# Loading an MoE layer's first weights during attention: 30 paced pieces issued by ScalarE in place of 15 halves in the sync engine's queue

## Chip, cores and metric

One NeuronCore of one Trainium2 chip runs the whole kernel. The metric is the device time of one execution in microseconds (us), the lower the better. The engines are TensorE (PE), VectorE (DVE), ScalarE (ACT), GpSimd (POOL) and the sync engine (SP). Each issues its own instructions in order; SP does nothing but issue DMAs.

## What is computed

Three layers follow one another, all in float32: linear attention with decay, a soft mixture of experts, and a sparse mixture with noisy top-2 gates.

```python
# attention: B, H, S, D = 4, 8, 768, 64
for t in range(S):
    state = gamma * state + outer(k[t], v[t])
    y[t] = scale * q[t] @ state
x = y as (3072, 512)
# soft MoE: E = 8 experts, 4 slots each, w1 (8, 512, 1024), w2 (8, 1024, 512)
logits = x @ phi
d = softmax(logits over tokens); slot_input = d.T @ x
slot_out[e] = relu(slot_input[e] @ w1[e]) @ w2[e]
x = softmax(logits over slots) @ slot_out
# sparse MoE: gates from x @ w_gate + softplus(x @ w_noise) * noise, top 2 of 8
out[token] += weight * (relu(x[token] @ w1b[e]) @ w2b[e])
```

## The kernel before

The attention runs over 24 chunks of 128 tokens (`NT` = 24, four batches of `NC` = 6). Chunk g needs two loads of 512 KB each: `load_kv(g)` (turned k, and v; a ring of 3 buffers) and `load_qk(g)` (turned q, and k by token; a ring of 4). A load waits until the chunk that used its buffer before is consumed: kv for the scores of chunk g - 3 and the decayed v, qk for the update of chunk g - 4. Both therefore become free at the end of PE's step g - 4 and are wanted when step g - 1 begins.

PE's order is written out by hand (`sequence_products`, line 768). Step t does the scores of chunk t + 1 (L655), the logit parts (L669) and the turned x (L695) of chunk t - 1, the logit rows of t - 2 (L684), the outputs of chunk t (L709, L719) and the state update (L730); after every few chunks come products of a softmax group (L751, L764). Before the first L669, in step 1, PE waits for `phi_full` and `ident_full`. DVE masks scores and keeps x, POOL decays v from chunk 2 on. ACT copies each chunk's results out of PSUM in `keep_chunk(t)` (L1047, L1055), with `keep_logits`, and takes the exponents of a group in `exp_slots`; its loop over t is at line 1070.

SP's queue is one order of issue. At the start: chunk 0 in quarters, constants, chunks 1 and 2, phi, ident, chunk 3. Then the loop at line 456: for each g from 3 to 23 `load_qk(g)`, `load_kv(g)`, and behind them as many halves of w1a as a running count asks for, `more = (g - 2) * (2 * E - 1) // (NT - 3)`. w1a is the first weight of the soft MoE, 8 experts of 2 MB in `w1a_home`; 7 experts and the first half of the eighth (`late_w1a`, its own buffer) are loaded so, as 15 halves of 1 MB (L450, L453), each counting 16 on the semaphore `w1a_early`. None of their homes is in use by the attention, so they wait for nothing themselves; they stand in SP's order. The other half of the eighth expert (L518) and w2a (L497 to L505) come after the attention, behind waits for PE's progress, then w1b (L511, L515) and w2b.

PE first reads w1a in the product at L839, after the attention and its softmax sums, where it waits for `w1a_early` to be full (line 828).

Of the kernel before, what the change touches and what calls it, by code (L numbers as in the profile page):

```python
# [15 lines left out]
def build_program(nc, chunks, phi, w1a, w2a, w_gate, w_noise, noise, w1b, w2b, consts, out, dims):  # L16
# [3 lines left out]
    NT = B * NC  # L20
    DM = H * D
    DC = DM // P
    E = w1a.shape[0]
# [33 lines left out]
    with ExitStack() as ctx:  # L57
        def sb(name, shape, dt):
            return ctx.enter_context(nc.sbuf_tensor(name, shape, dt))

        def sem(name):
            return ctx.enter_context(nc.semaphore(name))
# [4 lines left out]

        UNIT = DC * F
        LATE = UNIT // 2
        w_region = sb("w_region", [P, 8 * UNIT], F32)  # L70
        sw_region = sb("sw_region", [P, UNIT], F32)
        s_region = sb("s_region", [P, 2 * UNIT], F32)
        r_region = sb("r_region", [P, 3840], F32)
        late_w1a = sb("late_w1a", [P, LATE + 2 * DM], F32)

# [3 lines left out]
        def work_tile(r, n):  # L79
            used[r] += n  # L80
            assert used[r] <= UNIT
            return work[r][:, used[r] - n:used[r]]

        kv_in = [work_tile(0, 2 * DM) for _ in range(KV_DEPTH - 1)] + [late_w1a[:, LATE:LATE + 2 * DM]]
        qk_in = [work_tile(r, 2 * DM) for r in (0, 0, 1, 1)]
# [19 lines left out]
        def x_home(t):  # L105

            return x_last if t == NT - 1 else x_ring[(t - GROUPS[-1][0]) % len(x_ring)]
# [3 lines left out]
        def unit(u):  # L111
            return (s_region if u >= 8 else w_region)[:, u % 8 * UNIT:(u % 8 + 1) * UNIT]

        w1a_home = [unit(u) for u in (4, 5, 6, 0, 8, 1, 2, 3)]
# [45 lines left out]
        at = [UNIT]  # L160
# [73 lines left out]
        ahead = r_region[:, 3264:3264 + E * E].rearrange("p (e f) -> p e f", e=E)  # L234
# [19 lines left out]
        kv_full = [sem(f"kv_full{i}") for i in range(KV_DEPTH)]  # L254
# [24 lines left out]
        w1a_early = sem("w1a_early")  # L279
# [100 lines left out]
        def wait_consumed(engine, b, c):  # L380

            if c < 0:
                b, c = b - 1, c + NC
            if c == NC - 1:
                engine.wait_ge(x_t_ready, b * NC + NC)
            else:
                engine.wait_ge(update_done, b * (NC - 1) + c + 1)
# [5 lines left out]
        def group_ending(t):  # L393

            return [g for g in range(NG - 1) if GROUPS[g][1] == t]
# [20 lines left out]
        def _(sp):  # L416
# [4 lines left out]
            def load_kv(g):  # L421
                if g >= KV_DEPTH:

                    sp.wait_ge(scores_ready, g - KV_DEPTH + 1)
                    sp.wait_ge(v_decayed, g - KV_DEPTH + 1)
                load_words(kv_in[g % KV_DEPTH], g, 0, kv_full[g % KV_DEPTH])

            def load_qk(g):
                if g >= QK_DEPTH:
                    wait_consumed(sp, (g - QK_DEPTH) // NC, (g - QK_DEPTH) % NC)  # L430
                load_words(qk_in[g % QK_DEPTH], g, 2 * DM, qk_full[g % QK_DEPTH])
# [11 lines left out]
            sp.dma_start(phi_sb[:, :, :], phi.rearrange("(c p) s -> p c s", p=P)).then_inc(phi_full, 16)  # L443
            sp.dma_start(ident_stack[:, :], consts[:, ident_at:ident_at + P + SL]).then_inc(ident_full, 16)

            HALF = UNIT // 2

            def w1a_half(e, half):
                words = slice(half * HALF, (half + 1) * HALF)
                sp.dma_start(w1a_home[e][:, words], w1a[e, :, words]).then_inc(w1a_early, 16)  # L450

            def late_w1a_words(first, last):
                sp.dma_start(late_w1a[:, first:last], w1a[E - 1, :, first:last]).then_inc(w1a_early, 16)  # L453

            ahead = 0
            for g in range(3, NT):
                load_qk(g)
                load_kv(g)
                more = (g - 2) * (2 * E - 1) // (NT - 3)
                for half in range(ahead, more):  # L460
                    if half < 2 * (E - 1):
                        w1a_half(half // 2, half % 2)
                    else:
                        late_w1a_words(0, LATE)
                ahead = more
                if g == NC:
                    sp.dma_start(gates[:, :, 0:E], w_gate.rearrange("(c p) e -> p c e", p=P)).then_inc(small_full, 16)
                    sp.dma_start(gates[:, :, E:2 * E], w_noise.rearrange("(c p) e -> p c e", p=P)).then_inc(small_full, 16)
            assert ahead == 2 * E - 1

            def load_w2b(o):

# [22 lines left out]
            def load_w2a_words(e, first, last):  # L495
                words = slice(first, last)
                sp.dma_start(w2a_home[e][:, words], w2a[e, :, words]).then_inc(w2a_full[e], 16)  # L497

            def load_w2a(e):

                sp.wait_ge(ring_used, (None, None, 1, 2, 3, 5, 7, 8)[e])
                if e == E - 1:
                    sp.dma_start(w2a_home[e][:, LATE:UNIT], w2a[e, :, LATE:UNIT]).then_inc(w2a_last_full, 16)
                else:
# [12 lines left out]
            wait_consumed(sp, B - 1, NC - 3)  # L517
            sp.dma_start(w1a_home[E - 1][:, LATE:UNIT], w1a[E - 1, :, LATE:UNIT]).then_inc(w1a_last_full, 16)  # L518
            sp.wait_ge(scores_ready, NT)
            sp.wait_ge(v_decayed, NT)  # L520
            load_w2a_words(E - 1, 0, LATE)
            sp.dma_start(noise_t, noise[:, :, :]).then_inc(noise_full, 16)
# [120 lines left out]
        def _(pe):  # L643
# [179 lines left out]
            for d in range(DC):  # L823
                last = nc.tensor.transpose(bank[4][:, d * P:(d + 1) * P], slot_acc[:, d * P:(d + 1) * P], ident[:, :])
            last.then_inc(slot_in_turned, 1)
            pe.wait_ge(slot_in_ready, 1)
            pe.wait_ge(den_kept, NG)
            pe.wait_ge(w1a_early, 16 * (2 * E - 1))

            for e in range(E):  # L830
                w = w1a_home[e].rearrange("p (c f) -> p c f", c=DC)
# [2 lines left out]
                for d in range(DC):  # L834
                    if e == E - 1:
                        w = (late_w1a[:, 0:LATE] if (d + 1) * F <= LATE else w1a_home[e]).rearrange("p (c f) -> p c f", f=F)
                    at = e * DC * SL + d * SL
                    for j in range(REP):
                        last = nc.tensor.matmul(bank[5][j * SL:(j + 1) * SL, 0:F // REP], in_blocks[:, at:at + SL],  # L839
                                                w[:, d, j * F // REP:(j + 1) * F // REP],  # L840
                                                start=(e == 0 and d == 0), stop=(e == E - 1 and d == DC - 1))
# [7 lines left out]
            for n in range(F // REP // P):  # L849
                last = nc.tensor.transpose(bank[4][:, n * P:(n + 1) * P], h1_4[:, n * P:(n + 1) * P], ident[:, :])  # L850
            last.then_inc(h1_turned, 1)
            pe.wait_ge(h1_ready, 1)
            for e in range(E):
                w = w2a_home[e].rearrange("p (c m) -> p c m", c=FC)
                pe.wait_ge(w2a_full[e], 32 if e < 2 else 16)
                for f in range(FC):
                    if e == E - 1 and (f + 1) * DM > LATE:
                        pe.wait_ge(w2a_last_full, 16)
                    at = e * FC * SL + f * SL
                    for j in range(REP):  # L860
                        last = nc.tensor.matmul(bank[5][j * SL:(j + 1) * SL, 0:P], h1_blocks[:, at:at + SL],  # L861
                                                w[:, f, j * P:(j + 1) * P],
                                                start=(e == 0 and f == 0), stop=(e == E - 1 and f == FC - 1))
                last.then_inc(ring_used, 1)
                if e == 2:
                    pe.wait_ge(c_ready, 1)
                    for i in range(NT // REP):
                        last = nc.tensor.transpose(bank[2 + i // 4][:, i % 4 * P:(i % 4 + 1) * P],
                                                   c_prob[:, i * REP:(i + 1) * REP, :].rearrange("p t s -> p (t s)"),
                                                   ident[:, :])  # L870
# [7 lines left out]
            for d in range(DC):  # L878
                last = nc.tensor.matmul(bank[6][:, 256:256 + 2 * E], slot_out_t[:, d, :, :].rearrange("p r s -> p (r s)"),
                                        gates[:, d, :], start=(d == 0), stop=(d == DC - 1))  # L880
# [3 lines left out]
            for i in range(NT // REP):  # L884
                last = nc.tensor.matmul(bank[7][:, i * REP * 2 * E:(i + 1) * REP * 2 * E], c_t[:, i, :],
                                        g_diag[:, :, :].rearrange("p r e -> p (r e)"), start=True, stop=True)
# [148 lines left out]

        @block.scalar
        def _(act):
            def keep_logits(t):
                act.wait_ge(logits_done, t + 1)
                nc.scalar.activation(logits[:, t, :], rows_at, ACT.Copy).then_inc(logits_kept, 1)  # L1040

            def keep_chunk(t):
                act.wait_ge(parts_done, t + 1)
                if t > 1:

                    act.wait_ge(logits_done, t - 1)
                nc.scalar.activation(logit_parts[t % 2], parts_at, ACT.Copy).then_inc(parts_kept, 1)  # L1047
                for n in range(NG - 2):
                    if GROUPS[n][0] == t - len(x_ring):

                        act.wait_ge(slot_in_done, n + 1)
                if t == NT - 1:
                    keep_logits(t - 1)
                act.wait_ge(x_turned, t + 1)
                nc.scalar.activation(x_home(t), bank[T_X][:, :], ACT.Copy).then_inc(x_kept, 1)  # L1055
                if 0 < t < NT - 1:
                    keep_logits(t - 1)
# [8 lines left out]
            def keep_den(g):  # L1066
                act.wait_ge(den_done, g + 1)
                nc.scalar.activation(den_part[:, g, :], den_at, ACT.Copy).then_inc(den_kept, 1)

            for t in range(NT):  # L1070
                keep_chunk(t)
                for g in group_ending(t - 2):
                    exp_slots(g)
                    if g < NG - 2:
                        keep_den(g)
# [665 lines left out]
```

## Time and profile before

| what | value |
|---|---|
| median of 3 runs | 548.78 us (547.09 to 551.18) |
| the profiled execution's own time | 547.3 us |
| its span | 545.6 us |
| mean granted TensorE clock | 0.969 |
| PE busy | 496.7 us, 91% of the span |
| ACT busy | 185.3 us, 34% |
| SP's queue (q1) | 92.89 MB, 44.0% of 16 engines' span |

The span goes from the first to the last instruction; the time also holds what lies around it. Times of events below are counted from the span's start. PE, PEld (weight loads), DVE, ACT and POOL are the engines; SPq is SP's stream of DMA issues. A name such as w_region<-chunks gives destination and source. L1223 is a line of the kernel. In brackets behind a row stands the idle time ahead of it and what ended it.

### The profile page before, as it was taken

The numbers are of one execution on the slowest core, as the hardware profiler recorded it, in microseconds if no ns is written. First come the engines' busy times: TensorE is split into PE (matmuls) and PEld (weight loads), VectorE is DVE, ScalarE is ACT, GpSimd is POOL, SyncE is SP. The second block draws the span as 40 slices with busy tenths as digits, with TensorE's granted clock in tenths as the row PEclk, the third lists the DMA queues.
The fourth block names the chain that finished last, engine by engine and source line by source line (L and its number), as shares of the span: only waits on it lengthen the run. The fifth ranks groups of instructions, "written<-read, shape, count | busy, mean of one in ns | idle before, by whom it ended". The sixth has DMA issues, their size and how long they took to land.

```text
span 545.6 us, 13537 instructions
## 1 busy us (share of the span) xinstructions
PE 496.7 (91%) x4845; PEld 294.6 (54%) x4846; DVE 277.1 (51%) x449; ACT 185.3 (34%) x345; POOL 257.9 (47%) x216
## 2 busy tenths in 40 slices
PE   4898989997977568799999999999999999999995
PEld 4686777873476344345545455454554545545452
DVE  1775757565411698573564645454646242332422
ACT  0121222222000835773645544536352222322210
POOL 1222221212000016455686868686887766656543
PEclk9999999998997688899999999999999999999998
DMA  7999999988999999415554452123232343333410
GB/s 274 358 353 417 373 379 389 336 337 305 420 424 426 403 414 380 165 51 193 188 191 136 125 179 55 30 52 52 36 59 43 47 57 44 47 50 41 55 24 1
DMA packets 32358, 107.91 MB, mean 198 GB/s; under 512 B 11567, under 2 KB 12831, under 8 KB 27840
## 3 DMA queue, kind: packets, MB, share of 16 engines
q1 hardware_dynamic: 18144, 92.89, 44.0%
q0 software_dynamic: 14176, 14.49, 14.7%
q8 instruction: 26, 0.43, 0.3%
q14 instruction: 12, 0.10, 0.1%
HBM read 93.87 MB, written 29.43 MB: 226 GB/s over the span
## 4 chain that ended last, share of the span: by engine, by line
PE 81%; DMA 7%; DVE 6%; issue 3%; ACT 1%; POOL 1%; SPq 0%; DVEq 0%; POOLq 0%
PE ps L988 51%; PE ps L971 5%; PE ps L655 4%; PE ps L719 4%; DMA late_w1a<-chunks 3%; PE ps L861 3%; PE ps L839 3%; DMA w_region<-chunks 3%; PE ps L695 2%; PE ps L709 2%; PE ps L730 1%; PE ps L669 1%; DMA rec_region<-records,idx 1%; PE ps L751 1%; PE ps L922 1%
## 5 line engine op out<-in xcount | busy, mean ns | idle before, releaser
L988 PE MATMUL ps<-w_region,s_region 128*128 (+1 forms) x1320 | 294.9, 380 | 1.1 <-ACT s_region L1177 1.1
L988 PEld LDWEIGHTS ps<-w_region,s_region 128*128 128x128 f16 x1320 | 127.1, 98 | 144.8 <-issue 2.6
L1607 DVE SCALAR_TENSOR_TENSOR s_region<-ps,s_region 128x1024 f16<-128x1024 f32 x55 | 67.4, 1225 | 147.0 <-ACT s_region L1177 147.0
L1177 ACT ACTIVATE s_region<-ps 128x1024 f16<-128x1024 f32 x55 | 56.3, 1024 | 182.3 <-PE ps L971 182.3
L606 POOL DMA_INDIRECT out<-s_region,rec_region x41 | 55.8, 1361 | 52.7 <-DVE s_region L1636 49.9
L612 POOL DMA_INDIRECT out<-s_region,rec_region x42 | 67.9, 1616 | 15.1 <-issue 12.2
L600 POOL DMA_INDIRECT rec_region<-records,idx x55 | 62.0, 1127 | 24.8 <-issue 16.5
L546 POOL TENSOR_TENSOR s_region<-w_region,s_region 128x512 f32<-128x512 f32 x14 | 14.8, 1058 | 51.4 <-PE ps L730 26.7
L971 PEld LDWEIGHTS ps<-s_region,sw_region 128*128 (+1 forms) x440 | 29.7, 99 | 15.7 <-issue 3.0
L1636 DVE TENSOR_SCALAR s_region<-ps,rec_region,y_scale 128x512 f32<-128x512 f32 x42 | 33.8, 805 | 6.5 <-PE ps L988 4.6
L971 PE MATMUL ps<-s_region,sw_region 128*128 128x128 f16 x440 | 34.5, 222 | 1.9 <-ACT sw_region L1130 1.9
L1047 ACT ACTIVATE s_region<-ps 128x128 f32<-128x128 f32 x24 | 6.7, 278 | 83.8 <-PE ps L669 83.8
L1408 DVE SCALAR_TENSOR_TENSOR w_region<-w_region,w2b_scale 128x2048 f16<-128x2048 f32 x14 | 32.6, 2342 | 0.0
L1230 DVE TENSOR_TENSOR sw_region<-ps,s_region 128x512 f32<-128x512 f32 x24 | 16.6, 691 | 24.7 <-PE ps L719 24.7
L576 POOL PARTITION_ALL_REDUCE w2b_sum<-w2b_sum x8 | 3.2, 400 | 53.2 <-ACT w_region L1108 52.7
L1090 ACT ACTIVATE w_region<-w_region,w2b_scale 128x2048 f16<-128x2048 f32 x14 | 27.8, 2001 | 0.7 <-DVE w2b_scale L1402 0.7
L606 POOL DMA_INDIRECT out<-r_region,rec_region x13 | 18.1, 1393 | 17.5 <-DVE r_region L1636 16.7
L1108 ACT ACTIVATE r_region<-w_region 128x2048 f16<-128x2048 f32 x12 | 23.0, 1915 | 0.0
L612 POOL DMA_INDIRECT out<-r_region,rec_region x13 | 20.7, 1591 | 4.4 <-issue 3.4
L546 POOL TENSOR_TENSOR s_region<-late_w1a,s_region 128x512 f32<-128x512 f32 x8 | 8.3, 1042 | 28.5 <-PE ps L730 14.0
L1223 DVE TENSOR_TENSOR sw_region<-ps,s_region 128x512 f32<-128x512 f32 x24 | 15.4, 683 | 12.4 <-PE ps L655 12.4
L1223 DVE TENSOR_TENSOR s_region<-ps,s_region 128x512 f32<-128x512 f32 x24 | 15.3, 677 | 6.6 <-PE ps L655 6.6
(248 smaller groups left out, 568.8 us busy)
## 6 DMA issues: line engine op xcount, KB each, us to landing
w_region<-moe_w SPq DMA_DIRECT2D x11, 2048.0 KB, 8.6
w_region<-moe_w SPq DMA_DIRECT2D x15, 1024.0 KB, 9.8
w_region<-chunks SPq DMA_DIRECT2D x26, 512.0 KB, 7.3
w_region<-moe_w SPq DMA_DIRECT2D x24, 512.0 KB, 17.2
s_region<-moe_w SPq DMA_DIRECT2D x4, 2048.0 KB, 15.1
sw_region<-chunks SPq DMA_DIRECT2D x12, 512.0 KB, 7.7
late_w1a<-chunks SPq DMA_DIRECT2D x8, 512.0 KB, 8.6
s_region<-moe_w SPq DMA_DIRECT2D x2, 1024.0 KB, 10.9
```

Of the source, the lines that this page charges most:

```text
L546: nc.gpsimd.tensor_tensor(v_dec[c % 2].rearrange("p (h d) -> p h d", h=H), v_in[r].rearrange("p (h d) -> p h d", h=H), v_dec_by.unsqueeze( ...
L600: nc.gpsimd.indirect_dma_start(rec_i[:, i * RW:(i + 1) * RW], None, records[:, :], bass.IndirectOffsetOnAxis(ap=idx[:, i:i + 1], axis=0), ...
L606: nc.gpsimd.indirect_dma_start(out[:, :], bass.IndirectOffsetOnAxis(ap=rec_i[:, i * RW + SL + 1:i * RW + SL + 2], axis=0), y_sb[i % DEPTH] ...
L612: nc.gpsimd.indirect_dma_start(out[:, :], bass.IndirectOffsetOnAxis(ap=rec_i[:, i * RW + SL + 2:i * RW + SL + 3], axis=0), y_sb[i % DEPTH] ...
L971: last = nc.tensor.matmul(bank[2 + 2 * r + f // 4][:, f % 4 * P:(f % 4 + 1) * P], sw_parts[:, bass.ds(e, 1), f * P:(f + 1) * P].rearrange( ...
L988: last = nc.tensor.matmul(bank[6 + r], h[:, r, f, :], w2b_parts[:, bass.ds(o, 1), part, f, :].rearrange("p e m -> p (e m)"), start=(first ...
L1090: nc.scalar.activation(w2b_parts[:, e, 0, chunks, :], w2b_in[e].rearrange("p (c m) -> p c m", c=FC)[:, chunks, :], ACT.Copy, scale=w2b_sca ...
L1177: nc.scalar.activation(h_hi[:, r, :, :].rearrange("p c t -> p (c t)").rearrange("p (a n) -> p a n", a=2), ps[:, 2 + 2 * r:4 + 2 * r, :], A ...
L1223: last = nc.vector.tensor_tensor(probs[c % 2][:, i, :, :], bank[SC[c % 2][i]][:, :].rearrange("p (n t) -> p n t", n=NP), causal[:, :].unsq ...
L1408: last = nc.vector.scalar_tensor_tensor(out=w2b_parts[:, e, 1, chunks, :], in0=w2b_in[e].rearrange("p (c m) -> p c m", c=FC)[:, chunks, :] ...
L1607: nc.vector.scalar_tensor_tensor(out=h_lo[:, r, :, :].rearrange("p c t -> p (c t)").rearrange("p (a n) -> p a n", a=2), in0=ps[:, 2 + 2 * ...
L1636: nc.vector.tensor_scalar(y_sb[r], bank[6 + u % 2], rec[:, bass.ds(i * RW + SL, 1)], y_scale[:, bass.ds(o, 1)], ALU.mult, ALU.mult).then_i ...
```

## The change

The halves of w1a leave SP's loop. ACT issues w1a instead, in 30 pieces of 512 KB (`PIECE`, a quarter of an expert). It waits for `kv_full[0]` and issues 4 pieces; then, before it copies chunk t, it issues as many as bring the count to `4 + (t + 1) * 26 // 20`, capped at 30. So one more goes out before chunk 0, then one or two per chunk, the last before chunk 19. PE waits for 30 pieces in place of 15 halves. The total of bytes and their homes are as before.

```diff
+        PIECE = UNIT // 4
+        W1A_PIECES = ((E - 1) * UNIT + LATE) // PIECE
+        W1A_FIRST = 4
...
-            ahead = 0
             for g in range(3, NT):
                 load_qk(g)
                 load_kv(g)
-                more = (g - 2) * (2 * E - 1) // (NT - 3)
-                for half in range(ahead, more):
-                    if half < 2 * (E - 1):
-                        w1a_half(half // 2, half % 2)
-                    else:
-                        late_w1a_words(0, LATE)
-                ahead = more
...
-            pe.wait_ge(w1a_early, 16 * (2 * E - 1))
+            pe.wait_ge(w1a_early, 16 * W1A_PIECES)
...
+            def load_w1a(n):
+                e, at = n * PIECE // UNIT, n * PIECE % UNIT
+                home = late_w1a if e == E - 1 else w1a_home[e]
+                act.dma_start(home[:, at:at + PIECE], w1a[e, :, at:at + PIECE]).then_inc(w1a_early, 16)
...
+            act.wait_ge(kv_full[0], 16)
+            for n in range(W1A_FIRST):
+                load_w1a(n)
+            loaded = W1A_FIRST
             for t in range(NT):
+                more = min(W1A_PIECES, W1A_FIRST + (t + 1) * (W1A_PIECES - W1A_FIRST) // (NT - 4))
+                for n in range(loaded, more):
+                    load_w1a(n)
+                loaded = more
                 keep_chunk(t)
```

## Rows read from the trace of the kernel before

**Rows 1.** The page's chain that ended last, by engine.
```profile
PE 81%; DMA 7%; DVE 6%; issue 3%; ACT 1%; POOL 1%; SPq 0%; DVEq 0%; POOLq 0%
```

**Rows 2.** Busy time by stretch: busy us per engine, granted clock, DMA share, GB/s.
```profile
0.00:10.00 10.00, 2.69 (x22) 2.41 (x25) 1.91 (x4) 1.28 (x1) 0.78 (x9) 1.00 0.68 227
10.00:20.00 10.00, 8.47 (x127) 7.40 (x124) 4.69 (x9) 0.88 (x2) 2.96 (x10) 1.00 1.01 366
...
40.00:50.00 10.00, 8.80 (x156) 7.02 (x150) 5.86 (x12) 1.84 (x8) 2.08 (x2) 1.00 1.02 420
...
200.00:210.00 10.00, 7.49 (x108) 5.79 (x112) 8.57 (x21) 5.36 (x13) 2.15 (x2) 0.83 1.02 413
```

**Rows 3.** Waits of PE, 5.5 to 125 us: us in total, times, longest.
```profile
PE ps L655 <- DMA w_region<-chunks: 8.1, 4, 5.2
...
PE ps L655 <- DMA late_w1a<-chunks: 1.5, 4, 0.5
```

**Rows 4.** PE in order of time, 12 to 30 us.
```profile
14.16 1.16 PE L655 MATMUL ps<-sw_region,late_w1a 64*128 64x128 f32 x16 [0.20 <-DMA late_w1a<-chunks]
16.64 0.43 PE L669 MATMUL ps<-sw_region,s_region 128*32 128x128 f32 x8 [1.32 <-DVE sw_region L1230]
...
19.67 1.16 PE L655 MATMUL ps<-sw_region,w_region 64*128 64x128 f32 x16
...
24.75 1.16 PE L655 MATMUL ps<-w_region 64*128 64x128 f32 x16 [0.74 <-issue]
```

**Rows 5.** SP's issues in order of time: start, duration, line, tile.
```profile
2.19 1.85 SPq L418 DMA_DIRECT2D w_region<-chunks  x4
...
5.27 0.54 SPq L418 DMA_DIRECT2D late_w1a<-chunks  x1
...
6.50 0.76 SPq L444 DMA_DIRECT2D ident_stack<-consts  x1
...
9.42 6.88 SPq L418 DMA_DIRECT2D w_region<-chunks  x3
...
30.83 0.46 SPq L450 DMA_DIRECT2D w_region<-moe_w  x1
...
38.97 0.46 SPq L450 DMA_DIRECT2D w_region<-moe_w  x1
```

**Rows 6.** Chain that ended last, in order of time: start, us, what.
```profile
41.60 11.40 DMA w_region<-chunks
53.05 1.16 PE ps L655 x16
```

**Rows 7.** Lines L450 and L515 (ns min/median/max); ACT's wait for L669.
```profile
L450 SPq DMA_DIRECT2D w_region<-moe_w x12: 422/434/610, 16.3 to 101.6; - x12
...
L515 SPq DMA_DIRECT2D w_region<-moe_w x20: 328/432/6496, 167.6 to 197.3; - x20
...
ACT s_region L1047 <- PE ps L669: 83.8, 24, 15.0
```

**Rows 8.** DMA issues near 2.2, 5.3, 6.5 and 9.4 us: us to landing.
```profile
w_region<-chunks SPq DMA_DIRECT2D x1, 256.0 KB, 5.3
...
late_w1a<-chunks SPq DMA_DIRECT2D x1, 512.0 KB, 8.8
...
ident_stack<-consts SPq DMA_DIRECT2D x1, 80.0 KB, 8.1
...
w_region<-chunks SPq DMA_DIRECT2D x1, 512.0 KB, 7.7
```

**Rows 9.** L515's times to landing, and the records' write beside it.
```profile
DMA to landing us min/median/max: 9.3/19.2/23.2
...
records<-rec_region POOLq DMA_DIRECT2D x1, 840.0 KB, 8.3
```

**Rows 10.** PE alone by stretch: busy us, granted clock, DMA share, GB/s.
```profile
129.60:133.00 3.40, 1.52 (x24) 1.00 0.87 323
133.00:136.40 3.40, 3.40 (x37) 0.50 1.07 405
```

More of the change, by code:

```diff
@@ L444, in _ @@
             sp.dma_start(ident_stack[:, :], consts[:, ident_at:ident_at + P + SL]).then_inc(ident_full, 16)
[L446 to L453, printed above, removed]
-            ahead = 0
             for g in range(3, NT):
@@ L468, in _ @@
                     sp.dma_start(gates[:, :, E:2 * E], w_noise.rearrange("(c p) e -> p c e", p=P)).then_inc(small_full, 16)
-            assert ahead == 2 * E - 1
             def load_w2b(o):
```

## The prediction

> **What bounds the kernel now.** I read the shares first, then the table of stretches, then who made TensorE wait, then the sync engine's issues with their times to landing. By the page's chain [rows 1] the end hangs by 81% on PE and by 7% on DMA, so transfers can hold up little of the whole. The change touches the first 120 us. There both are nearly full [rows 2]: in 10 to 20 us PE is busy 8.47 us and the DMA share is 1.01, in 40 to 50 us 8.80 us and 1.02. The price of the transfers stands in one view, TensorE's waits after its first load [rows 3]: L655, the scores of the next chunk, waited for w_region chunks 8.1 us in 4 times, the longest 5.2 us, and for late_w1a chunks 1.5 us in 4 times. The 5.2 us is the very first load, which no edit touches. That leaves 8.1 - 5.2 + 1.5 = 4.4 us in seven waits, of which 0.2 us is chunk 2's [rows 4]. So late chunks cost 4.2 us after the start.
>
> Why they are late: SP's queue holds w1a's halves (1 MB) between the chunks' halves (512 KB). By the code's rule, (g - 2) * 15 // 21, they come after chunks 7, 8 and 9 in three successive steps; the first is issued at 30.83 and the third at 38.97 us [rows 5]. Such a step moves 2.10 MB, at 0.415 MB per us (420 and 413 GB/s in the full stretches of [rows 2]) 5.1 us, against a step of 4.3 us (scores at 19.67 and 24.75 us, less the 0.74 us in front of the latter, [rows 4]). The chunk half issued at 41.60 us then took 11.4 us, and the scores that wanted it started at 53.05 us, as it landed [rows 6]. Its time from issue to need is two steps and a little, some 9.5 us at the kernel's pace without waits.
>
> **Part 1, moved: w1a leaves SP's queue.** The bytes stay: 15 halves of 1 MB become 30 pieces of 512 KB. After the start a step has 2 chunk pieces and 1.3 of w1a (26 pieces over 20 steps). At 0.524 MB / 0.415 = 1.26 us each that is 3.3 x 1.26 = 4.2 us, where the old rule gave 3.43 piece-lengths on average and 4 in its bursts. The new pairs are at least three steps apart. I take the 4.2 us of waits as removed; bounds 0 and -4.2. What is late after that is Part 4.
>
> **Part 2, added: 30 issues on ACT.** Issuing a w1a half took SP 0.42 to 0.61 us, median 0.43 [rows 7]. 30 x 0.43 = 13 us, at most two ahead of one keep_chunk: 0.9 us. ACT waited 83.8 us in 24 times for L669, the longest 15.0 us before the first [rows 7]; (83.8 - 15.0) / 23 = 3.0 us a step cover the 0.9 us. Behind the issues on ACT stand keep_chunk, keep_logits and the exponents, and PE waits for those; the cost is 0 while no issue blocks. One can block: the longest issue of L515 took 6.5 us [rows 7], with some nine loads outstanding. ACT has five outstanding at the start, when it has nothing else to do until 17 us, and later one or two. I take 0; the upper bound is one block less its cover, 6.5 - 3.0 = +3.5 us; below 0 nothing, since ACT is given only more to do. PE wants all of w1a only behind the attention, and the last piece is issued before chunk 19 is copied.
>
> **Part 3, added: five pieces at the very start.** This weighs most. ACT waits for kv_full[0], which lands at 2.19 + 5.3 = 7.5 us [rows 5, 8], issues four pieces, and then the fifth, which stands before keep_chunk(0) and its wait. All are issued by 7.5 + 5 x 0.43 = 9.7 us. At that time SP's own loads are backlogged, and PE lives on them: chunk 2's first half lands at 5.27 + 8.8 = 14.1 us, ident at 6.50 + 8.1 = 14.6 us, chunk 3's at 9.42 + 7.7 = 17.1 us [rows 5, 8], with the DMA share at 1.01 [rows 2]. There is no room: five pieces are 5 x 1.26 = 6.3 us of transfer. Before the change the first of w1a was issued at 16.3 us [rows 7], behind all of these.
>
> How much of the 6.3 us gets ahead of which load depends on how two queues share the engines. The trace has one place with two queues busy: GpSimd's write of the records landed in 8.3 us while SP's w1b pieces around it took up to 23.2 us [rows 9]. So the second queue did not stand behind the first's backlog, it was served beside it, and the rate was 413 GB/s in that stretch [rows 2]. With equal shares ACT's pieces move from some 2 us after their issue, 9.3 us, and what SP has still to move then takes double until they are through. For ident 14.6 - 9.3 = 5.3 us of transfers remain, so it lands between 14.6 + 5.3 = 19.9 us (equal bytes) and 14.6 + 6.3 = 20.9 us (equal turns: ident's and phi's small packets each alternate with a large one). PE waits for phi_full and ident_full before the first L669, which ran at 16.64 us [rows 4]: it moves to 20.0 to 21.0 us, by 3.4 to 4.4. Chunk 2's scores (14.16 us) move to 18 to 19 us and are the earlier of the two. Chunk 3 lands at 17.1 + 6.3 = 23.4 us and is wanted at 19.67 + 3.4 to 4.4 = 23.1 to 24.1 us. So the start shifts by 3.7 to 4.4 us; I take +4.1. As bounds I keep 0 (ACT's pieces yield) and +6.3 (all of them ahead of all that PE wants).
>
> The clock comes on top. In 129.60 to 133.00 us PE was busy 1.52 of 3.40 us; in the next 3.40 us the granted clock was 0.50, with PE busy throughout [rows 10]. In the shifted start PE has 1.16 us of scores between 14 and 20 us and nothing else, so I expect the lower level (1.2 GHz) in the first steps after it. 3.40 us at half speed do 1.7 us less work: taken +1.7, bounds 0 and +3.4 (two such stretches).
>
> The Trainium skill, "TensorE: Matmul & The Clock Gate" (HAM oscillation), warns that matmul groups separated by waits for DMA fall back to the slow clock. It speaks against this change, and the rows at 129.60 us agree in direction; the sum by it would be the one below.
>
> **Part 4: what is late next.** Demand is 4.2 us of transfers in a step of 4.3 us, 4.5 us with the softmax groups' work: the queues fill 93 to 98%. A chunk's two halves beside two pieces need about 2 + 4 x 1.26 + 1 = 8 us from issue to landing, against 9.5. It fits barely: +0.5 us taken, bounds 0 and +4.2 (as many waits as before). Behind the attention nothing gains: w2a's loads wait for PE's own progress, and that part moves as a block with the attention's end.
>
> **The sum.** +4.1 (start) + 1.7 (clock) - 4.2 (waits gone) + 0.5 (waits new) + 0 (ACT) = +2.1 us. On the profiled execution's own 547.3 us that is 549.4. That execution lies 1.5 us below the median of the three runs, 548.78, from which it is 550.9. Between the two, nearer the median, I say 550.5 us.
>
> **Rivals.**
> A, faster. The second queue gets only what the first leaves, or its service comes later than I think; the start costs nothing and the waits go: -4.2 + 0.5 = -3.7, 545.1 us. For it: the DMA share is only 0.68 in the first 10 us [rows 2]. Against: it is 1.01 in the next ten. It decides if ident still lands by 16 us.
> B, no change. The transfers bound as a whole, and how they are ordered gives and takes the same: 548.8 us; or the start shifts and the clock stays up, +0.4: 549.2. For it: the share of 1.01 and 1.02. Against: PE waited for chunks [rows 3] while w1a, which it wants only behind the attention, was moved ahead of them.
> The Trainium skill, "DMA: Bandwidth & Descriptors" (Issuing engines are not separate DMA queues), says that issuing on several engines saves only issue time, as all run on the same 16 engines. By it alone the time is B's 548.8. The 413 GB/s beside 420 with one queue agree as to the rate; on the order no run here speaks yet.
> C, slower. With equal shares a step with two w1a pieces has 4 x 1.26 = 5.0 us of transfers, 0.7 over a step; the pacing makes six such steps. Once chunks land later than the 9.5 us, each costs PE its excess: 6 x 0.7 = 4.2 in place of 0.5, and the sum is 2.1 + 3.7 = +5.8: 554.6 us. For it: 93 to 98%, and 11.4 us seen. Against: single steps recover where three in a row did not.
> D, slower. An issue blocks ACT: 550.9 + 3.5 = 554.4 us. Against: never nine outstanding.
>
> **How the numbers follow.** Forecast 0.45, A 0.12, B 0.20, C 0.15, D 0.08. A measurement of this kernel tells about 1% from no change, 5.5 us: faster is below 543.3, slower above 554.3. A reaches below that only with luck: 0.04. Half or more of C and D, and the forecast's upper end (clock 3.4, start 6.3, waits kept), lie above: 0.19. The same: 0.77. The range, 545.0 to 555.5, goes from A to a little beyond C.
>
> **What would show it.** Right: PE waits 3 to 5 us for DMA between 14 and 22 us, ident takes 13 to 15 us to land in place of 8.1, the granted clock is 0.50 somewhere in 17 to 30 us, later waits for chunks are under 1 us in sum, and ACT's issues take 0.4 to 0.6 us. Wrong: no wait at the start (A); chunk waits of 0.5 us in many later steps (C); an ACT issue above 2 us with PE waiting for parts_kept (D). If the attention ends earlier than before, Part 3 is wrong.

## The result, and the profile after

The changed kernel takes 561.64 us (median of 4 runs, 557.81 to 564.81) against 549.56 us of the kernel before (4 runs): a ratio of 1.0234, 95% interval 1.0181 to 1.0288. It is slower by some 12 us; 550.5 us was forecast. The profiled execution took 558.9 us, 11.6 more than that of before; its span is 557.2 us. The interval is clear of no change, and it reaches both sides of 2%. PE's lines stand 15 lower in the changed kernel: L655 is now L640, L669 is L654, L684 is L669, L839 is L824. L418 is L421, and ACT's issues of w1a are L1026. All medians and ratios below are of fast runs; three slow ones (743.74 us in the change's second set, 558.76 in e3, 554.81 in e9) are not in them.

The chain that ended last, as in [rows 1]: the transfers' share rose from 7 to 8%, and phi now stands in it with 3% in the list by line.

```profile
PE 79%; DMA 8%; DVE 6%; issue 3%; SPq 1%; ACT 1%; POOL 1%; DVEq 0%; POOLq 0%
```

The table of stretches, to set beside [rows 2]:

```profile
0.00:10.00 10.00, 2.99 (x24) 2.71 (x27) 1.91 (x4) 0.90 (x1) 0.92 (x10) 1.00 0.71 234
10.00:20.00 10.00, 6.01 (x59) 5.31 (x56) 3.67 (x7) 0.38 (x1) 2.70 (x9) 1.00 1.05 408
...
40.00:50.00 10.00, 7.01 (x85) 5.76 (x83) 4.38 (x10) 1.91 (x6) 1.04 (x1) 0.83 0.97 389
```

Between 10 and 20 us PE is busy 6.01 us where it was 8.47, while the queues carry more (408 GB/s in place of 366): what they carry there is not what PE wants. A second hole lies at 40 to 50 us. TensorE's waits up to 125 us, beside [rows 3]:

```profile
PE ps L640 <- DMA w_region<-chunks: 10.6, 4, 5.0
PE ps L640 <- DMA late_w1a<-chunks: 3.8, 2, 3.1
PE ps L704 <- DVE s_region L1244: 2.1, 1, 2.1
PE ps L654 <- DMA s_region<-moe_phi: 1.8, 1, 1.8
```

Less the first load, waits for chunks went from 4.4 to 10.6 - 5.0 + 3.8 = 9.4 us, and a wait for phi is new. Where they lie shows in the order of time, beside [rows 4]; the last two rows are chunk 7, the rows before them the start:

```profile
17.02 2.08 PE L640 MATMUL ps<-sw_region,late_w1a 64*128 64x128 f32 x16 [3.09 <-DMA late_w1a<-chunks]
20.86 0.66 PE L654 MATMUL ps<-sw_region,s_region 128*32 128x128 f32 x8 [1.75 <-DMA s_region<-moe_phi]
21.45 1.12 PE L680 MATMUL ps<-ident_stack,sw_region 128*128 128x128 f32 x4
22.49 1.13 PE L694 MATMUL ps<-w_region,s_region 64*64 64x128 f32 x16
23.55 1.85 PE L704 MATMUL ps<-s_region 128*64 128x128 f32 x16
25.23 0.63 PE L715 MATMUL ps<-s_region,w_region 128*64 128x64 f32 x16
25.80 1.16 PE L640 MATMUL ps<-sw_region,w_region 64*128 64x128 f32 x16
...
45.70 2.08 PE L640 MATMUL ps<-sw_region,w_region 64*128 64x128 f32 x16 [2.99 <-DMA w_region<-chunks]
47.71 0.65 PE L654 MATMUL ps<-sw_region,s_region 128*32 128x128 f32 x8
```

The scores of chunk 2 wait until 17.02 us. The first L654 runs at 20.86 us, 4.22 later than at 16.64, and the scores of chunk 3 at 25.80, 6.13 later than at 19.67. The 1.9 us between the two shifts is the clock: until 25 us the products take 1.6 to 1.8 times as long as a step later (0.66 in place of 0.42, 2.08 in place of 1.16). After the wait at chunk 7 the same comes again, here with the clock on record:

```profile
45.60:49.00 3.40, 3.30 (x28) 0.50 1.00 404
```

The load that chunk 7 waited for, from the chain in order of time, beside [rows 6]:

```profile
34.88 10.78 DMA w_region<-chunks
...
45.70 2.08 PE ps L640 x16
```

It took 10.8 us to land, where the worst of before took 11.4; the evenly paced pieces have not brought it down. Times to landing of the start's loads, beside [rows 8] (chunk 2's half, phi, ident, chunk 3's half), each from the stretch in which it was issued:

```profile
late_w1a<-chunks SPq DMA_DIRECT2D x1, 512.0 KB, 11.6
...
s_region<-moe_phi SPq DMA_DIRECT2D x1, 64.0 KB, 14.6
...
ident_stack<-consts SPq DMA_DIRECT2D x1, 80.0 KB, 14.3
...
w_region<-chunks SPq DMA_DIRECT2D x1, 512.0 KB, 14.0
```

ACT's issues of w1a and its wait for the first product of a chunk's logits, beside [rows 7]:

```profile
L1026 ACTq DMA_DIRECT2D w_region<-moe_w x24: 334/335/687, 6.6 to 106.7; - x24
...
ACT s_region L1037 <- PE ps L654: 83.2, 24, 11.2
```

The w1b pieces, behind the attention, land some 1.7 us later than in [rows 9]; the records' write beside them is as it was:

```profile
DMA to landing us min/median/max: 6.3/20.9/24.9
...
records<-rec_region POOLq DMA_DIRECT2D x1, 840.0 KB, 7.9
```

The issues of w1a cost ACT a third of a microsecond each at the median, and it still waits 83.2 us for PE. They are not what costs.

The sum of the two profiles: the scores of chunk 3 are 6.1 us late, the scores of chunk 23 8.4 us (122.47 against 114.06), the first product with w1a 8.7 us (140.89 against 132.16), the end 11.6 us. So 6.1 us were lost at the start, 2.6 us in the rest of the attention, and 2.9 us behind it. The 2.6 us are a balance: after the start the waits for chunks are 2.1 us more than before, the products behind chunk 7's wait take 1.5 us more at the lower clock, and some short waits of before for other things are gone.

### The profile page after: what moved, and what is told of

Its sections match the earlier page's. It is cut to its first block, busy times and chain, and to the rows that moved or that the text cites. A ratio compares the mean times of both kernels' runs of the same rounds, so it can differ in the third digit from the quotient of the medians.

```text
span 557.2 us, 13552 instructions
## 1 busy us (share of the span) xinstructions
PE 501.3 (90%) x4845; PEld 298.7 (54%) x4846; DVE 276.1 (50%) x449; ACT 185.3 (33%) x345; POOL 257.5 (46%) x216
## 3 DMA queue, kind: packets, MB, share of 16 engines
q0 software_dynamic: 14176, 14.49, 14.6%
## 4 chain that ended last, share of the span: by engine, by line
PE 79%; DMA 8%; DVE 6%; issue 3%; SPq 1%; ACT 1%; POOL 1%; DVEq 0%; POOLq 0%
PE ps L973 51%; PE ps L956 5%; DMA w_region<-chunks 4%; PE ps L704 3%; PE ps L846 3%; PE ps L640 3%; PE ps L824 3%; DMA s_region<-moe_phi 3%; DMA late_w1a<-chunks 2%; PE ps L680 2%; PE ps L694 2%; PE ps L715 1%; PE ps L654 1%; PE ps L736 1%; SPq L421 1%
## 5 line engine op out<-in xcount | busy, mean ns | idle before, releaser
L531 POOL TENSOR_TENSOR s_region<-w_region,s_region 128x512 f32<-128x512 f32 x14 | 14.6, 1042 | 58.1 <-PE ps L715 35.7
L1037 ACT ACTIVATE s_region<-ps 128x128 f32<-128x128 f32 x24 | 6.7, 278 | 83.2 <-PE ps L654 83.2
L1406 DVE SCALAR_TENSOR_TENSOR w_region<-w_region,w2b_scale 128x2048 f16<-128x2048 f32 x14 | 32.6, 2341 | 0.0
## 6 DMA issues: line engine op xcount, KB each, us to landing
w_region<-moe_w SPq DMA_DIRECT2D x24, 512.0 KB, 20.9
```

Source lines behind the costliest of these rows:

```text
L1406: last = nc.vector.scalar_tensor_tensor(out=w2b_parts[:, e, 1, chunks, :], in0=w2b_in[e].rearrange("p (c m) -> p c m", c=FC)[:, chunks, :] ...
```

## The experiments

Theory 1, formed on these profiles: on each DMA engine the two queues take turns packet by packet. ACT's 4 KB packets therefore delay what SP has queued, most of all where SP's packets are small (phi, ident, gate weights). Theory 2: the transfers are simply too many for the attention, in whatever order. Each ratio is to runs of the kernel before made beside it; it can differ by 0.1 to 0.25% from the quotient of the medians given below. "Early" counts the pieces issued by 12 us.

| run | w1a issued by | pieces | early | gate weights | ratio to before, 95% |
|---|---|---|---|---|---|
| the change | ACT | 512 KB | 5 | in the attention | 1.0234 (1.0181 to 1.0288) |
| the change again | ACT | 512 KB | 5 | in the attention | 1.0184 (1.0121 to 1.0247) |
| e5 | ACT | 1 MB | 2 | in the attention | 1.0257 (1.0205 to 1.0310) |
| e2 | ACT | 512 KB | 5 | behind | 1.0196 (1.0138 to 1.0255) |
| e4 | ACT | 256 KB | 10 | in the attention | 1.0109 (1.0055 to 1.0163) |
| e1 | ACT | 512 KB | none | in the attention | 1.0076 (1.0039 to 1.0112) |
| e6 | ACT | 512 KB | none | behind | 1.0067 (1.0031 to 1.0103) |
| e9 | ACT | 256 KB | none | in the attention | 1.0011 (0.9974 to 1.0048) |
| e3 | SP | 512 KB | 4 before chunk 3, 1 behind | in the attention | 1.0043 (1.0009 to 1.0076) |
| e8 | SP | 512 KB | 1 behind chunk 3 | in the attention | 0.9985 (0.9956 to 1.0013) |
| e11 | SP | 512 KB | 2 behind chunk 3 | in the attention | 0.9949 (0.9927 to 0.9972) |
| e10 | SP | 512 KB | 1 behind chunk 3 | behind | 0.9945 (0.9926 to 0.9964) |
| e12 | SP | 512 KB | 2 behind chunk 3 | behind | 0.9941 (0.9914 to 0.9967) |

**e1: no early pieces.**

```diff
-            act.wait_ge(kv_full[0], 16)
-            for n in range(W1A_FIRST):
-                load_w1a(n)
-            loaded = W1A_FIRST
+            loaded = 0
             for t in range(NT):
-                more = min(W1A_PIECES, W1A_FIRST + (t + 1) * (W1A_PIECES - W1A_FIRST) // (NT - 4))
+                keep_chunk(t)
+                more = min(W1A_PIECES, (t + 1) * W1A_PIECES // (NT - 3))
                 for n in range(loaded, more):
                     load_w1a(n)
                 loaded = more
-                keep_chunk(t)
```

> The change, but ACT issues no piece before it has copied chunk 0; 30 pieces then go out behind the copies of chunks 0 to 20, 1.43 a chunk. Theory 1 (the two queues take turns packet by packet, so ACT's pieces delay what PE waits for at the start, and delay it most where SP's packets are small: phi, ident, the gate weights): phi is on time again, the first product of the logits (L654 of the changed kernel, 20.86 us there, 16.64 us before) is back at 16.5 to 17, no half clock at 20 to 25 us, 5.5 to 6 us less than the change; the wait of about 3 us at chunk 7, behind the gate weights, stays. In all about 555 us where the change has 561.6. Theory 2 (the transfers as a whole are too much and the attention ends when they end, whatever their order): the 6 us come back as later waits for chunks, and the time is that of the change within 2 us.

552.99 us, 8.7 below the change's 561.64 (4.8 below its second set of runs, 557.82), and still 4.2 above before. The start was back (scores of chunk 3 at 19.66 us). Theory 2 falls for the start: the time did not come back as waits. But the rest of the attention was no better than before; its waits for chunks, the first load not in them:

```profile
PE ps L640 <- DMA w_region<-chunks: 4.2, 4, 1.9
...
PE ps L640 <- DMA late_w1a<-chunks: 0.9, 2, 0.7
```

That is 5.1 us, where before had 4.4 and where I had forecast 0.5. The wait that I expected at chunk 7 stood at chunk 6 instead, 1.92 us. Here one piece is seen to overtake. Chunk 6's load was issued at 24.46 us and a piece on ACT at 26.21; their times to landing:

```profile
w_region<-chunks SPq DMA_DIRECT2D x1, 512.0 KB, 10.2
...
w_region<-moe_w ACTq DMA_DIRECT2D x1, 512.0 KB, 6.4
```

So the piece, issued 1.75 us later, landed 2.1 us earlier (32.6 against 34.7 us), and the scores of chunk 6 started at 34.72 us.

**e2: the gate weights behind the attention.**

```diff
-                if g == NC:
-                    sp.dma_start(gates[:, :, 0:E], ...)
-                    sp.dma_start(gates[:, :, E:2 * E], ...)
...
             sp.dma_start(noise_t, noise[:, :, :]).then_inc(noise_full, 16)
+            sp.dma_start(gates[:, :, 0:E], ...)
+            sp.dma_start(gates[:, :, E:2 * E], ...)
```

> The change, but the two loads of the gate weights (32-byte packets, 512 of them each) are issued behind the attention, after the noise. Theory 1 (turns packet by packet: each small packet of SP's lets a 4 KB packet of ACT's go first, so SP's chunks 7 and 8 stand behind gate weights and several pieces): the load of chunk 7's kv half takes 7 us in place of 10.8, the wait of 2.9 us at chunk 7 and the half clock after it go, 3.5 to 4.5 us less than the change; the start is as slow as in the change. Theory 2 (the total of the transfers): nothing changes by more than 1 us, the gate weights are 32 KB in all.

558.51 us, within a microsecond of the second set of runs of the change (557.82). A miss for that part of theory 1: the load of chunk 7 took 9.5 us (7 expected) and its scores waited 1.69 us; chunk 23's came at 123.02 us. The second profile of the change, with the gate weights in the attention, has nearly the same: 9.7 us and a wait of 1.85. So the gate weights are not what makes chunk 7 late, and the 10.8 us and 2.99 of the first profile are in part its own. The run has the start's clock on record, though, which the change's profile lacks:

```profile
16.00:20.00 4.00, 2.08 (x16) 0.50 1.05 392
20.00:25.80 5.80, 4.98 (x54) 0.50 1.03 405
26.00:30.00 4.00, 4.00 (x78) 1.00 0.66 225
```

PE works at 1.2 GHz until some 26 us, then at 2.4. The scores at 12.07 us had taken 1.23 us, near the full clock's 1.16; the lower level stands behind the wait of 3.33 us for chunk 2.

**e3: the change's pieces and pace, in SP's queue.**

```diff
+            for n in range(W1A_FIRST):
+                load_w1a(n)
+            loaded = W1A_FIRST
             for g in range(3, NT):
                 load_qk(g)
                 load_kv(g)
+                more = min(W1A_PIECES, W1A_FIRST + (g - 2) * (W1A_PIECES - W1A_FIRST) // (NT - 4))
+                for n in range(loaded, more):
+                    load_w1a(n)
+                loaded = more
```

> Pieces of 512 KB at the change's pace, but in SP's queue: 4 behind chunk 3's qk half, then behind each chunk's two loads as many as the change's rule gives. Same bytes, same order of size and nearly the same time of issue, one queue. Theory 1 (the second queue is what costs): phi and chunk 2 are as before, chunk 3 waits (its kv half lands at 17.1 + 5.0 = 22.1 us, wanted at 19.67, so 2.4 us, with at most one stretch of half clock, 0 to 1.7 us), the gate weights cost nothing, later waits are 0 to 3 us: 548 to 553 us. Theory 2 (the bytes at the start and the pace cost, whichever queue): 558 to 562, as the change.

Here `load_w1a` issues on SP. The first four do not stand behind chunk 3's qk half, as was meant, but before both of chunk 3's loads (issued from 7.38 us on), and the fifth behind them. 550.73 us, as theory 1 had it, and 10.9 and 7.1 below the change's two sets: same bytes, same pieces, nearly the same moments at the start (7.4 to 11.4 us, against 6.6 to 8.6), one queue. Chunk 3 paid for the early pieces:

```profile
23.58 2.08 PE L652 MATMUL ps<-sw_region,w_region 64*128 64x128 f32 x16 [3.80 <-DMA w_region<-chunks]
```

3.8 us where I expected 2.4 (its kv half landed at 23.5 us, not at 22.1), and the products behind it at the lower clock. After it all waits for chunks together were 9.9 - 5.7 (first load) - 3.8 = 0.4 us, and the longest time to landing of a chunk after 26 us was 8.6 us:

```profile
PE ps L652 <- DMA w_region<-chunks: 9.9, 3, 5.7
...
DMA to landing us min/median/max: 4.3/7.2/8.6
```

**e4: packets of 2 KB.**

```diff
-        PIECE = UNIT // 4
-        W1A_FIRST = 4
+        PIECE = UNIT // 8
+        W1A_FIRST = 8
```

> The change with pieces of 256 KB, 60 of them, 8 ahead and twice the count at each step: the same bytes at the same time, in packets of 2 KB in place of 4 KB. Theory 1 (turns packet by packet, not byte by byte): ACT's queue gets a third of the bytes while both are busy, not half. Chunk 2's kv half lands about 15.5 us in place of 17.0, phi at about 18 in place of 20.6 (its 32 packets per engine let 32 of 2 KB through, 2.6 to 3.2 us, not 5), and chunk 7's delay shrinks by a third or more. 3 to 5 us less than the change, unless the shorter packets themselves move slower. Rival (the engines share by bytes, or by whole loads): phi and chunk 2 land when they do in the change, and the time is the same or up to 3 us longer, from 60 issues in place of 30.

554.27 us, 7.4 and 3.6 below the change's two sets, with the same bytes. The ten early pieces go out from 7.0 to 11.5 us, the change's five from 6.6 to 8.6, but both queues are full from there on. Chunk 2's half and phi, issued at 5.11 and 6.08 us:

```profile
late_w1a<-chunks SPq DMA_DIRECT2D x1, 512.0 KB, 10.8
s_region<-moe_phi SPq DMA_DIRECT2D x1, 64.0 KB, 12.5
```

phi took 12.5 us in place of 14.6, chunk 2's half 10.8 in place of 11.6; its scores began at 15.92 us, not 17.02. Half the packet, fewer bytes ahead of the same SP packets: shares go by turns. The rival, shares by bytes, falls. The turns can also be counted. q1 is SP's queue, q10 ACT's; in each row stand packets, MB and share of the engines' time, first in the change from 16 to 18 us, then here from 14 to 16 us:

```profile
q10 hardware_dynamic: 210, 0.77, 95.8%
q1 hardware_dynamic: 207, 0.03, 9.0%
...
q10 hardware_dynamic: 352, 0.64, 86.2%
q1 hardware_dynamic: 348, 0.10, 21.4%
```

As many packets of either queue pass, whatever they carry: while phi's small packets pass one by one, w1a gets nearly all of the bytes. ACT issued 60 times, up to 1.44 us each, and this once reached PE: behind the issue at 72.84 us ACT was late, and PE waited 0.70 us for it (L704, at 74.71 us).

**e5: packets of 8 KB.**

```diff
-        PIECE = UNIT // 4
-        W1A_FIRST = 4
+        PIECE = UNIT // 2
+        W1A_FIRST = 2
```

> The change in pieces of 1 MB (8 KB packets), 2 ahead and none more before the copy of chunk 0: 2.1 MB early in place of 2.6 MB. Theory 1 (turns by packets): SP's packets ahead of chunk 2's last (about 29 per engine) let all 16 of ACT's 8 KB packets through, so chunk 2's kv half lands at about 14.1 + 5.0 = 19.1 us, later than the change's 17.0 although less is loaded early; phi lands within 1 us of it, earlier than the change's 20.6, since nothing is left to let through. Rival (shares by bytes): chunk 2's half lands at 17 us or earlier. Later two-to-one turns against the chunks: waits after chunk 4 of 6 us or more, time at or above the change's.

562.28 us. With 0.5 MB less loaded early, chunk 2's half landed later:

```profile
late_w1a<-chunks SPq DMA_DIRECT2D x1, 512.0 KB, 13.4
s_region<-moe_phi SPq DMA_DIRECT2D x1, 64.0 KB, 12.8
```

Its scores began at 18.87 us (expected 19.1 by turns, 17 or earlier by bytes), and phi landed with it, earlier than in the change. Both signs are what turns by packet give and nothing else that I had. The packets from 14 to 16 us:

```profile
q10 hardware_dynamic: 80, 0.54, 64.2%
q1 hardware_dynamic: 80, 0.31, 37.4%
```

The waits for chunks, the first load not in them, rose to 13.7 us.

**The change again.**

> The change itself, once more, beside the others. It asks how much of the 2.9 us that its first profile lost behind the attention (11.6 us in all, 8.7 at the attention's end) belongs to the change. If it belongs to it, the stretch from the first product with w1a to the end is again about 416 us, against 413.4 in the profile of before; if it is chance, it lies anywhere in 413.5 to 417, as in the four experiments so far (414.2, 415.6, 415.3, 416.7). The attention's end is 8 to 9.5 us late again, the time 560 to 562.

557.82 us, 8.8 above before (548.99). The attention's end was 8.5 us late again (140.62 against 132.16 us), but the rest took 554.2 - 140.62 = 413.6 us, against 413.4 before and 416.3 in the change's first profile:

```profile
140.57 0.04 issue
140.62 1.93 PE ps L824 x32
```

So the 2.9 us behind the attention are not the change's. That stretch takes 413.6 to 416.7 us in the profiles of the experiments, with w1a on either queue; the kernel before has one profile, and it is the shortest. Why it varies was not tried.

**e8: even pieces in SP's queue, one behind chunk 3's loads.** The kernel before, with one edit.

```diff
-                more = (g - 2) * (2 * E - 1) // (NT - 3)
-                for half in range(ahead, more):
-                    ...
+                more = (g - 2) * W1A_PIECES // (NT - 3)
+                for n in range(loaded, more):
+                    load_w1a(n)
```

> The kernel before with only its pieces and pacing changed: 30 pieces of 512 KB in SP's queue, (g - 2) * 30 // 21 of them by chunk g, so one or two behind each chunk, none before chunk 3. Theory 1 (one queue with an even pace serves the chunks in time; the second queue and the early pieces cost, the pace gains): the start is as before (scores of chunk 3 at 19.7 us), the waits for chunks from chunk 4 on fall from 4.2 us to under 1.5 us, the longest time to landing of a chunk after 26 us falls from 11.4 to about 9 us, and the time is 2.5 to 4 us below before: 545 to 546.5. Theory 3 (the run with pieces in SP's queue was free of waits only since five pieces were out of the way early): with 3.43 in place of 3.3 pieces a step the waits come back, 548 to 549.

548.01 us against 548.99: no difference that 12 runs could tell. The waits after the first load were 2.9 us, 2.2 of them at chunk 8. Between the two forecasts: the even pace removes 1.5 of the 4.4 us of waits, not all. A miss is the longest time to landing of a chunk after 26 us, 11.3 us where I expected 9:

```profile
DMA to landing us min/median/max: 5.6/7.3/11.3
```

**e9: no early pieces, 2 KB packets, on ACT.** e1's edit with e4's `PIECE`.

> As the run with no piece before the copy of chunk 0, but in 60 pieces of 256 KB (2 KB packets). It asks why chunks still waited 5.1 us there, with the start on time. Theory 1 (ACT's queue takes turns with the chunks by packets, and pieces issued after a chunk's load overtake it): with 2 KB packets ACT gets a third, the longest time to landing of a chunk falls from 10.2 to 9 or below, waits after the start to 2 to 3.5 us, time about 550 to 551. Rival (the total of transfers a step, or ACT's issues themselves): the waits stay at 5 us or grow, 553 or more.

549.23 us, 3.8 below e1. The waits after the first load fell from 5.1 to 2.9 us, the longest time to landing from 10.2 to 9.6, where I expected 9. The profile shows the gain only after the start: from the scores of chunk 3 to those of chunk 23 it took 95.1 us in place of 97.0, but it had lost 1.7 us to the lower clock before, so its attention ends where e1's does (134.93 against 135.05 us).

**e10, e11, e12: can both kernels be beaten?** e8 with the gate weights behind the attention (e10), with two pieces behind chunk 3's loads (e11, below), and with both (e12).

```diff
-                more = (g - 2) * W1A_PIECES // (NT - 3)
+                more = min(W1A_PIECES, 2 + (g - 3) * (W1A_PIECES - 2) // (NT - 4))
```

> The run with even pieces in SP's queue, and the gate weights' two loads moved behind the attention. There the one wait for a chunk above 1 us was 2.2 us, for chunk 8, whose kv load took 9.5 us; one of SP's issues right behind the gate weights took 2.2 us. If the gate weights are what makes chunk 8 late, that wait goes to under 0.5 us, and the time is 2 us below the run with them (548.0), 546. If it is the fill of the queue (3.43 pieces a step) the wait stays within 1 us, and so does the time, as it did in the changed kernel when the gate weights were moved.

> The run with even pieces in SP's queue, but two pieces behind chunk 3's loads in place of one, and 28 over the 20 steps after (1.4 a step in place of 1.43). Chunk 4's kv half then lands at about 23.2 us and is wanted at 24.0 or later. If the bytes that the attention has to move in its first 50 us are the limit (fill of the queue), two pieces early are right on the edge: start as before, chunk 8's wait 1 to 3 us, time 546.5 to 549. If chunk 4 or 3 is late instead (start slower by 1 us or more), 549 to 551: then even 1 MB ahead in the only queue is too much.

> Both edits of the last two together. If each helps: all waits for chunks after the first under 1 us in sum, 545 us. If neither does: 548, as with even pieces alone.

546.54, 547.37 and 546.43 us against 549.49: all three are faster than before, by 0.5 to 0.6%. Their intervals don't tell them apart, and they overlap with that of e8 too. e10's forecast of 546 held in time, but not cleanly in its reason: its profile has 2.8 us of waits (8.3 less 5.5) against e8's 2.9. e11 has 3.5. e12 has the least waits after the first load of any run, 1.7 us, with no time of a chunk to landing above 9.4 us after 26 us:

```profile
PE ps L648 <- DMA late_w1a<-chunks: 0.9, 2, 0.7
PE ps L648 <- DMA w_region<-chunks: 0.8, 1, 0.8
```

Its scores of chunk 23 begin at 109.68 us, 4.4 before those of the kernel before.

**e6: the second queue at its best.** e1's and e2's edits together.

> The second queue at its best, against one queue with the same bytes and nearly the same pace (546.5): ACT issues no piece before the copy of chunk 0, then 1.43 a chunk, and the gate weights are loaded behind the attention. Theory 1 (two queues by turns make a chunk's load share the engines with pieces issued after it): the start is on time, waits for chunks afterwards are 3 to 5.5 us, the longest time to landing of a chunk stays at 10 us or more, time 550.5 to 553.5. Rival (the ACT version was slow from chunk 0's side and the gate weights alone): waits under 1.5 us and 546 to 548, as with SP's queue.

552.03 us, in the expected range, with 8.0 - 5.9 + 2.2 = 4.3 us of waits:

```profile
PE ps L639 <- DMA w_region<-chunks: 8.0, 4, 5.9
PE ps L639 <- DMA late_w1a<-chunks: 2.2, 3, 1.7
```

Its twin in SP's queue is e10 at 546.54, and e1's is e8: 5.5 and 5.0 us. In the profiles, the attention ends 2.2 and 3.7 us later (135.00 against 132.76, 135.05 against 131.40). The twins differ in more than the queue: SP issues its first piece at some 10 us, behind chunk 3's loads, ACT at some 18 us, and what follows goes out about a step later.

## Why the prediction was wrong

**Part 3 (the start) was right in its sum and its mechanism.** Forecast: L669 at 20.0 to 21.0 us, measured 20.86; ident at 19.9 to 20.9, measured 6.49 + 14.3 = 20.8; chunk 2's scores at 18 to 19, measured 17.02, outside it; shift +4.1 and clock +1.7, together 5.8, measured 4.2 and 1.9, together 6.1. e4 and e5 show the mechanism, and the case "equal turns" was the true end of the range that I gave. The wait at 20.86 us ended with ident (20.8), not with phi (20.6), though the row names phi. One input was off without harm: kv_full[0] was full at 6.6 us, not at 7.5, so the pieces went out 0.9 us earlier.

**Part 1 failed.** "I take the 4.2 us of waits as removed" is the wrong step. After chunk 3 the change waited 5.6 + 3.8 - 3.1 = 6.3 us for chunks (of the 9.4, 3.1 is chunk 2's) and lost 1.5 us to the clock after chunk 7's wait: chunk 23 had slipped by 2.3 us more than chunk 3 (8.4 less 6.1). I had put -4.2 + 0.5 = -3.7 there. A miss of 6 us, more than the whole forecast. I counted transfers per step (4.2 against 4.3 us), which is a matter of the pace, and took the order for neutral. The even pace alone does shorten the waits, but in one queue and not to nothing: e3 had 0.4 us of waits after chunk 3, e8 2.9. In two queues nearly the same pace waits 5.1 (e1) and 4.3 us (e6). Behind one another, a chunk's load waits only for what was issued before it. In turns, the pieces that ACT issues after it share the engines with it. e1 shows a piece overtaking a single load, and the change has it at chunk 7: the piece issued at 36.62 us, 1.7 us behind chunk 7's load, landed 0.2 us before it. How much of the loss it explains is shown less sharply than at the start. The time from the scores of chunk 3 to those of chunk 23, which leaves the start out, follows queue and packet size: 94.4 us before; 101.4 in e5 (8 KB packets on ACT), 96.5 to 97.0 in the change, its second profile, e2 and e1 (4 KB), but 93.8 in e6 (4 KB too); 95.1 and 92.7 in e9 and e4 (2 KB); 90.1 to 92.6 in the five runs with 512 KB pieces on SP. What the later moment of issue adds in e1 and e6 was not told apart from the queue.

**Part 4 failed with it.** "About 8 us from issue to landing, against 9.5": the longest was 10.8 us in the change, 10.0 to 10.2 in e6 and e1, 8.6 in e3. Only e3 is near my 8. Nor is one queue enough for it: e8, e10 and e11 have 11.3, 11.1 and 10.8 us, with fewer waits than e1. The longest time to landing does not tell how much PE waits. The +0.5 taken was at the wrong end of 0 to +4.2.

**Part 2 was right.** 30 issues on ACT at 0.33 to 0.69 us cost nothing here; rival D did not occur in the change. e4, with 60 issues, has 0.7 us of it.

**The rivals.** C came nearest, both in its mechanism (equal shares, chunks landing past 9.5 us) and in sign: it named +5.8 us, and the profile has 8.7 at the attention's end. Its sign was only half met: not 0.5 us in many later steps, but 3.0, 1.4, 0.7 and 1.2 us in four. Its price took the excess of two-piece steps only. A is refuted by the start. B's reading of the Trainium skill's "DMA: Bandwidth & Descriptors" (Issuing engines are not separate DMA queues), that issuing on another engine saves issue time and otherwise changes nothing, is refuted for the order: 5.0 to 5.5 us between the twins, 7.1 to 10.9 us with the early pieces (e3 against the change). The same page (Queues, rings and completion order) says that each engine alternates between its queues by packets; e4 and e5 agree with that, and so do the counts (207 against 210). The page has several descriptors in a packet; the profile's packets here are single rows, and what is equal is their number. I had this as one of two ends at the start and did not carry it into the rest of the attention.

**The last 2.9 us** of the profiled 11.6 are scatter behind the attention, as the second profile of the change shows. The medians of the two sets give 12.1 and 8.8 us, the profiles' attention ends 8.7 and 8.5.

## What to carry to other kernels

A second DMA queue added no bandwidth here (404 to 408 GB/s in full stretches with two, 420 with one); it took every other packet from the first while both were full. So keep bulk prefetches out of a second queue while latency-bound loads run in the first, or issue them behind these in the same queue. Where a second queue is needed, small packets in it and large ones in the urgent queue shift the share (e4 against the change, e5 the other way), and urgent loads with tiny packets suffer most.

Pacing in pieces as small as the loads beside them gave nothing by itself that the runs can tell (e8, 0.9985). With the gate weights behind the attention or two pieces behind chunk 3's loads, or both, it gave 0.5 to 0.6% over the kernel before (e10, e11, e12).

## What the runs showed of the hardware that I had not expected

Small packets are the weak side of turns by packet: 64 KB of phi, asked for before any piece of w1a, took 14.6 us in place of 8.5. The issue of the second gate weight took SP 1.86 us (31.56 us) in the change, but 0.68 in the kernel before; moving both away changed nothing clear in e2. And moving less data early can make the load beside it later: 2.1 MB in 8 KB packets delayed chunk 2's half to 13.4 us, 2.6 MB in 4 KB packets to 11.6.

What stays open: why chunk 7 in particular is late in the change and in e2 alike (its load took 10.8, in the second profile 9.7, and in e2 9.5 us), when the gate weights are not the cause and the one piece seen to overtake it is 1.26 us of transfer; why chunk 3's half landed 1.4 us later than expected in e3; and what scatters the 2 to 3 us behind the attention.
